# Two expert tiles taken out of the loop and run during the routing of a shared MLP and expert chain

**Profile.** One profiled execution on the slowest core, in us unless ns is written; L12 is line 12 of the kernel. 1 busy time (PEld: TensorE's weight loads), 2 busy tenths in 40 slices (PEclk: granted clock), 3 DMA queues, 4 the chain that ended last, 5 costly groups with the idle time before them and its releaser, 6 DMA issues.

```text
span 546.4 us, 9205 instructions
## 1 busy us (share of the span) xinstructions
PE 523.8 (96%) x3027; PEld 434.2 (79%) x3028; DVE 269.7 (49%) x407; ACT 204.3 (37%) x334; POOL 75.5 (14%) x79
## 2 busy tenths in 40 slices
PE   8999999999999999999999957999999999999994
PEld 8887888888888788888878846888888888778883
DVE  7676544443322222323222487948357657883231
ACT  2445444433322222322222472545253728752210
POOL 8860000000000000000000005122112122222000
PEclk9999999999999999999999976999999999999998
DMA  8973332312000000600031046947337365951000
GB/s 332 383 274 101 113 115 78 115 40 77 1 0 2 0 1 0 230 0 0 1 113 40 6 150 216 311 181 261 120 108 269 137 245 181 345 177 44 20 19 2
DMA packets 26061, 65.68 MB, mean 120 GB/s; under 512 B 3183, under 2 KB 3183, under 8 KB 26034
## 3 DMA queue, kind: packets, MB, share of 16 engines
q1 hardware_dynamic: 23250, 57.20, 30.0%
q0 software_dynamic: 2640, 7.61, 3.8%
q10 hardware_dynamic: 144, 0.52, 0.3%
HBM read 59.02 MB, written 7.34 MB: 121 GB/s over the span
## 4 chain that ended last, share of the span: by engine, by line
PE 89%; DVE 4%; DMA 2%; POOL 2%; issue 1%; ACT 1%; DVEq 0%; SPq 0%; ACTq 0%; POOLq 0%
PE bank L964 24%; PE bank L1049 24%; PE bank L1186 16%; PE bank L1173 14%; PE bank L938 4%; PE bank L1012 2%; PE bank L949 2%; DMA qk_t<-in_qk_cols 2%; DVE wexp L889 1%; PE bank L1059 1%; PE bank L1002 1%; PE bank L1024 1%; DVE wexp L728 1%; POOL le_mat L374 0%; ACT wexp L520 0%
## 5 line engine op out<-in xcount | busy, mean ns | idle before, releaser
L964 PE MATMUL bank<-x,win 128*128 (+1 forms) x576 | 139.2, 392 | 0.0
L1049 PE MATMUL bank<-wout,hsplit 128*128 128x512 f32 x576 | 137.4, 389 | 0.0
L1049 PEld LDWEIGHTS bank<-wout,hsplit 128*128 128x128 f32 x576 | 108.1, 188 | 22.4
L964 PEld LDWEIGHTS bank<-x,win 128*128 128x128 f32 x576 | 107.2, 188 | 22.7 <-issue 0.3
L1186 PE MATMUL bank<-wexp,h2T 128*128 x384 | 96.0, 399 | 2.7 <-DVE h2T L894 2.7
L1173 PE MATMUL bank<-wexp,xsT 128*128 x384 | 94.8, 396 | 0.0
L1186 PEld LDWEIGHTS bank<-wexp,h2T 128*128 128x128 f32 x384 | 70.1, 188 | 16.2 <-issue 3.4
L1173 PEld LDWEIGHTS bank<-wexp,xsT 128*128 128x128 f32 x384 | 71.2, 189 | 14.3 <-issue 0.2
L743 DVE TENSOR_TENSOR hsplit<-sq_h,hsplit 128x512 fp32r<-128x512 f32 x48 | 33.2, 692 | 83.2 <-ACT hsplit L537 83.1
L738 DVE TENSOR_TENSOR sq_h<-bank,relu_h 128x512 f32<-128x512 f32 x48 | 33.2, 691 | 79.7 <-ACT relu_h L528 79.7
L889 DVE TENSOR_TENSOR wexp<-raw_e,wexp 128x1024 f32 x56 | 65.2, 1219 | 5.8 <-ACT wexp L520 5.8
(11 more groups left out here) (146 smaller groups left out, 370.6 us busy)
## 6 DMA issues: line engine op xcount, KB each, us to landing
raw_e<-in_moe_w SPq DMA_DIRECT2D x64, 512.0 KB, 4.8
kv_n<-in_kv_rows SPq DMA_DIRECT2D x12, 512.0 KB, 7.3
qk_t<-in_qk_cols SPq DMA_DIRECT2D x11, 512.0 KB, 7.3
raw_in<-in_moe_w_in SPq DMA_DIRECT2D x16, 256.0 KB, 2.9
raw_out<-in_moe_w_out SPq DMA_DIRECT2D x16, 256.0 KB, 2.6
x_rows<-y_sb SPq DMA_DIRECT2D x12, 256.0 KB, 2.1
qk_t<-in_qk_cols ACTq DMA_DIRECT2D x1, 512.0 KB, 3.6
xs<-x_rows,slot_tok POOLq DMA_INDIRECT x17, 5.2
```

Of the source, the lines that this page charges most:

```text
L964: last = nc.tensor.matmul(bank[kt % 2][:, :], win[:, a, j, kt * P:(kt + 1) * P], x[:, blk, c, j, :], start=(j == 0 and (a, c) == THREE[0]) ...
L1049: last = nc.tensor.matmul(bank[4 + r][:, :], hsplit[:, kt % 2, a, r * P:(r + 1) * P], wout[:, c, kt, :], start=(kt == 0 and (a, c) == THRE ...
```

**Timings so far.**

| what | value |
|---|---|
| time, median of three runs | 547.6 us (547.58 to 548.06) |
| the profiled execution's own time / its span | 548.07 us / 546.4 us |
| TensorE busy, mean granted clock | 96% of the span, 0.981 |
| VectorE / ScalarE / GpSimd busy | 49% / 37% / 14% |
| chain that ended last | TensorE 89%, VectorE 4%, DMA 2%, GpSimd 2%, issue 1%, ScalarE 1% |
| shared MLP, up (L964) and down (L1049) products | 576 each, 139.2 and 137.4 us busy |
| expert tiles, up (L1173) and down (L1186) products | 384 each, 94.8 and 96.0 us busy |
| splitting expert weights in the loop, low part on VectorE (L889) | 56 times, 1219 ns each |
| splitting expert weights, high part on ScalarE (L520) | 56 times, 1050 ns each |

**Computes.**

```python
# attention: B=2, H=8, S=768, D=64, in blocks of 64 -> x of 1536 x 512
x = attn_out.transpose(0, 2, 1, 3).reshape(1536, 512)
h = np.maximum(x @ w_in, 0.0)            # shared MLP, 512 -> 2048 -> 512
x = h * h @ w_out
logits = x @ w_gate                      # routing over 8 experts
e_idx = np.argmax(logits, axis=1)
gate_w = softmax(logits)[range(N), e_idx]
eom = 1.0 / (1.0 + np.exp(-(x @ w_output_gate)))
for e in range(8):                       # 512 -> 1024 -> 512
    mask = e_idx == e
    h = np.maximum(x[mask] @ w1[e], 0.0)
    out[mask] = gate_w[mask, None] * eom[mask, e, None] * (h @ w2[e])
```

**Modification.** The shared MLP is no longer a loop over its blocks: each is written out. The rows of blocks 0 and 1 are also stored to a second array in memory. During the last block, the tokens of blocks 0 and 1 (eight tiles) are routed by themselves: up to 128 tokens of expert 0 and up to 128 of expert 1 are ranked, and their tokens, rows and scales put in a small table, by which GpSimd gathers two tiles. In the same block the weights of experts 0 and 1 are loaded through four buffers and split, each piece over the part of the shared weights that is used up; the shared weights are laid out by step for that. The logits of a block are made earlier in the next one. After the last block TensorE runs the two tiles, and between their parts the transposes, the logits, the ranks and the token table of all tokens. The tokens that went early are taken out of the counts and positions, and the loop runs what remains, starting with expert 0 again. The loop's weight splitting starts with expert 2. ScalarE no longer makes a part of the slot table; VectorE makes it all. The short TensorE products that only kept the clock up around the routing are gone. The core of the diff:

```diff
+    EARLY = 2
+    MINT = NT - EARLY
     PIECES = 8
     PW = (J * F2 + K2 * DM) // PIECES
-    assert B * D == P and J == PAIRS and U * B == BT and NC % U == 0 and H == E and BW == 512
+    KP = PW // DM
+    EARLY_PIECES = [(0, 0), (0, 1)]
+    for i in range(PIECES - 2):
+        EARLY_PIECES += [(1, i), (0, i + 2)]
+    EARLY_PIECES += [(1, PIECES - 2), (1, PIECES - 1)]
+
+    def early_count(e, i):
+        return EARLY_PIECES.index((e, i)) + 1
+
...
+                if blk < EB:
+                    n = BT * blk + r
+                    sp.dma_start(early_dram[n * P:(n + 1) * P, :], y_sb[:, r, :]).then_inc(early_rows, 16)
+
...
+            for i in range(4, PIECES):
+                sp.sem_inc(raw_e_in[i], 64)
+            for blk in range(EB):
                 for r in range(BT):
                     store_rows(blk, r)
 
+            for n, (e, i) in enumerate(EARLY_PIECES):
+                if n < 4:
+                    sp.wait_ge(up_mm, KT * EB)
+                else:
+                    sp.wait_ge(elo, n - 3)
+                load_piece(e, i, n % 4)
+            for r in range(BT):
+                store_rows(EB, r)
             for i in range(PIECES):
-                sp.wait_ge(logit_mm, i // (PIECES // (NB - 1)) + 1)
-                load_piece(0, i)
-            for r in range(BT):
-                store_rows(NB - 1, r)
-            for i in range(PIECES):
-                sp.wait_ge(elo, i + 1)
-                load_piece(1, i)
-            with sp.Fori(2, E) as e:
+                if i < 4:
+                    sp.wait_ge(elo, PIECES + i + 5)
+                elif i < 6:
+                    sp.wait_ge(logit_mm, NB)
+                else:
+                    sp.wait_ge(scales_ok, 1)
+                load_piece(2, i, i)
...
+            def scatter(t, tile, tok):
+                pool.wait_ge(e_y, tile + 1)
+                pool.indirect_dma_start(out=out, out_offset=bass.IndirectOffsetOnAxis(tok, 0),
+                                        in_=y2[:, t % 2, :], in_offset=None, bounds_check=N - 1,
+                                        oob_is_err=False).then_inc(tile_out[t % 2], 16)
+
+            pool.wait_ge(early_ok, 1)
+            pool.wait_ge(init_out, 32)
+            pool.wait_ge(early_rows, 16 * ET)
+            for t in range(EARLY):
+                pool.indirect_dma_start(out=xs_early[:, t, :], out_offset=None, in_=early_dram,
+                                        in_offset=bass.IndirectOffsetOnAxis(early_row[:, t:t + 1], 0)
+                                        ).then_inc(xe_in[t], 16)
+            scatter(0, 0, early_tok[:, 0:1])
+
             pool.wait_ge(slots_ok, 1)
-            pool.wait_ge(init_out, 16)
             pool.wait_ge(rows_out, 16 * NT)
-
             for t in range(RING):
                 gather(t)
+            scatter(1, 1, early_tok[:, 1:2])
...
+            def split_early(e, i):
+
+                n = early_count(e, i) - 1
+                act.wait_ge(raw_e_in[n % 4], 16 * (n // 4 + 1))
+                if e == 0:
+                    act.wait_ge(up_mm, KT * EB + 2 * i + 2)
+                elif i < PIECES - 1:
+                    act.wait_ge(down_mm, (KT - 1) * EB + 2 * i + 2)
+                else:
+                    act.wait_ge(y_mm, NT)
+                nc.scalar.copy(wexp[:, e, i, 0, :], raw_e[n % 4][:, :]).then_inc(ehi, 1)
...
+                    if last:
+                        if kt == 6:
+                            shifted_exp(0, ET, 1)
+                        if kt == 7:
+                            gate_exp(0, ET, 1)
+                        if kt == 14:
+                            act.wait_ge(xs_tr, 1)
+                            nc.scalar.copy(xsT[:, 0], heads(3)).then_inc(xsThi_ok, 1)
+                        if kt % 2 == 1:
+                            split_early(0, kt // 2)
+                        elif kt >= 4:
+                            split_early(1, kt // 2 - 2)
...
+            def early_slots():
+
+                dve.wait_ge(early_rank, 1)
+                link(nc.vector.tensor_tensor(own_terms[:, :, :], early_ranks[:, 0:ET, 0:EARLY], early_mine, ALU.mult))
+                link(nc.vector.tensor_reduce(own_rank[:, :], own_terms[:, :, :], AX.X, ALU.add))
+                for n in range(ET):
+                    nc.vector.tensor_scalar(in_slot_e[:, n, :], slot_iota[:, :], own_rank[:, n:n + 1], None, ALU.is_equal)
+                nc.vector.tensor_tensor(early_in[:, :, 0, :], early_mine,
+                                        tok_tile[:, 0:ET].unsqueeze(2).broadcast_to([P, ET, EARLY]), ALU.mult)
+                nc.vector.tensor_scalar(early_in[:, :, 1, :], early_mine, tok_part[:, 0:1], None, ALU.mult)
+                nc.vector.tensor_tensor(early_in[:, :, 2, :], early_mine,
+                                        row_tile[:, :].unsqueeze(2).broadcast_to([P, ET, EARLY]), ALU.mult)
+                for part in range(3):
+                    ins = nc.vector.tensor_tensor(early_in[:, :, 3 + part, :], early_mine,
+                                                  scale_parts[:, part, 0:ET].unsqueeze(2).broadcast_to([P, ET, EARLY]), ALU.mult)
+                ins.then_inc(early_tabs, 1)
+
+            def early_moved():
+
+                link(nc.vector.tensor_scalar(moved[:, 0:EARLY], early_ranks[:, ET, 0:EARLY], float(P), None, ALU.min))
+                nc.vector.tensor_tensor(thresholds[:, :, :], per_expert(full_tiles, E, NT),
+                                        moved[:, :].unsqueeze(2).broadcast_to([P, E, NT]), ALU.add)
+                nc.vector.tensor_scalar(start_terms[:, :, E], moved[:, :], -1.0, None, ALU.mult)
+                nc.vector.tensor_reduce(own_any[:, :], early_mine, AX.X, ALU.add)
+                link(nc.vector.tensor_scalar(own_flag[:, :], own_rank[:, :], float(P), float(-8 * N), ALU.is_lt, ALU.mult))
+                link(nc.vector.tensor_tensor(t_pos[:, 0:ET, E], own_flag[:, :], own_any[:, :], ALU.mult))
+
+            def early_result():
+                dve.wait_ge(early_slot, 1)
+                parts = bank[2][:, 0:6 * EARLY].rearrange("p (c e) -> p e c", c=6)
+                nc.vector.tensor_reduce(early_scale[:, :], parts[:, :, 3:6], AX.X, ALU.add)
+                nc.vector.tensor_reduce(row_sum[:, :], parts[:, :, 1:3], AX.X, ALU.add)
+                link(nc.vector.tensor_reduce(tok_sum[:, :], parts[:, :, 0:2], AX.X, ALU.add))
+                nc.vector.tensor_scalar(early_row[:, :], row_sum[:, :], float(ET * P), None, ALU.add)
+                nc.vector.tensor_scalar(early_tok[:, :], tok_sum[:, :], float(N), None, ALU.add).then_inc(early_ok, 1)
+
...
+                    if last:
+                        if kt == 6:
+                            choose(0, ET, 1)
+                        if kt == 7:
+                            gate_terms(0, ET, 1)
+                        if kt == 8:
+                            early_scales()
+                        if kt == 9:
+                            early_slots()
+                        if kt == 10:
+                            early_moved()
+                        if kt == 12:
+                            early_result()
+                        if kt == 14:
+                            rows_lo(0, 3)
+                        if kt % 2 == 1:
+                            split_early(0, kt // 2)
+                        elif kt >= 4:
+                            split_early(1, kt // 2 - 2)
...
+            hidden_lo(0, 0)
+            relu_half(0)
+            split_early(1, PIECES - 1)
+            rows_lo(1, XS)
+            hidden_lo(1, 0)
+            block_logits(EB, 7)
+            dve.wait_ge(rows_out, 16 * NT)
+            choose(ET, NT, 2)
+            sums = gate_terms(ET, NT, 2)
+            late = slice(ET, NT)
...
+            result(0, 0, early_scale[:, 0:1])
+            hidden_lo(0, 1)
+            relu_half(1)
+            dve.wait_ge(slot_mm, 1)
+            nc.vector.tensor_scalar(slot_tok[:, :], bank[7][:, 0:NTAB], float(N), None, ALU.add).then_inc(slots_ok, 1)
+            hidden_lo(1, 1)
...
+            result(1, 1, early_scale[:, 1:2])
+            rows_lo(EARLY, XS)
...
+            def ranks(bk, tiles, done):
+
+                width = (tiles + 1) * E
+                nc.tensor.matmul(bank[bk][:, 0:width], tri[:, :], onehot_b[:, 0:tiles + 1, :].rearrange("p t e -> p (t e)"),
+                                 start=True, stop=False, skip_group_check=True)
+                for n in range(tiles):
+                    last = nc.tensor.matmul(bank[bk][:, (n + 1) * E:width].rearrange("p (t e) -> p t e", e=E), ones[:, :],
+                                            onehot_b[:, n:n + 1, :].broadcast_to([P, tiles - n, E]),
+                                            start=False, stop=(n == tiles - 1), skip_group_check=True)
+                last.then_inc(done, 1)
+
+            def early_table():
+                pe.wait_ge(early_tabs, 1)
+                for n in range(ET):
```

(262 more changed lines are left out.)

491 lines of the change are left out of this document (242 added, 249 removed).

**Outcome.** The kernel now needs 2.6% less time.

The changed kernel takes 533.32 us (median of four runs, 532.55 to 534.52) against 547.76 us before on the same chip: a ratio of 0.9738, 95% interval 0.9719 to 0.9757, so 14.4 us less. The prediction was 535.0 us, between 531 and 540.

The account below looks back on a forecast made before the run. TensorE bounds the kernel except in the gap before the expert tiles; the 48.7 us stretch becomes about 35.5, 13 less, about 1 us is given back, net about 12.6: 535.0 us, range 531 to 540.

Parts of the forecast that it names:

- The gap before: Between last shared product and expert tiles, TensorE waits for VectorE's routing chain and the gather: worth 24.07 us.
- two tiles of 12.33 us: Two of sixteen expert tiles move into the gap, putting 24.66 us of TensorE work there.
- About 7 us of other TensorE work: Between last shared product and loop: transposes (0.45 us each), logits (1.69 us for twelve products), ranks and tables.
- The routing was said not to hide wholly: VectorE also splits hidden rows: table some 25 us behind last shared product, gathered rows at 31, 3 to 4 us waiting.
- In all the stretch was put at 35.5 us: From last shared product to the loop, 48.7 us up to the same point of work becomes about 35.5, 13 less.
- About 1 us was to be given back in the last shared block: Early ranks, the early table and one more transpose run on TensorE in that block, costing about 1 us.
- No weight piece stalled it: Last shared block: split weight pieces fit the product steps' slack; on the other side, late ones stall some 2 us.
- Both early tiles were taken to leave fourteen: Fourteen tiles should stay in the loop; a part filled early tile would need one more there, 12.33 us.
- The clock, 0.50 to 0.66 in the old gap: Rival from the experiments: the low clock is what the gap cost; holding it up gives 541 us or less; no chance given.
- The early weights: Rival from the experiments: first expert's weights ready at loop start give much of the gain, at most 541 us; no chance given.

**Why the prediction was right.**

The main cause of the 14.4 us is overlap: TensorE runs two expert tiles in the time in which it had waited for VectorE's routing. With everything else of the change kept (early routing, early weights), but no tile run early, and with fillers (short products on the identity matrix, put into TensorE's waits) that hold the clock at 1.00, the kernel took 548.18 us, as much as before (ratio 1.0009); running two tiles there and fourteen in the loop takes 533.32, or 14.9 us less. So two tiles, 24.7 us of products, cost the stretch some 10 us of time.

- *The gap before was taken as worth 24.07 us, and two tiles of 12.33 us as what moves into it.* This held. The stretch from the last shared product to the loop, counted to the same point of work, was 48.73 us; after, it is 32.96 us: from 315.82 to 348.78, which is the second loop tile's start at 361.11 less 12.33.
- *About 7 us of other TensorE work was put into that stretch.* It was 4.96: 1.74 transposes of the last rows, 1.85 logits, 0.36 for their way back, 0.40 ranks, 0.61 token table. The tiles with their transposes took 25.09 us, 24.66 were put.
- *The routing was said not to hide wholly, with 3 to 4 us of waiting for gathered rows, their split and the loop's start.* The step failed in part: the table came 23.7 us behind the last shared product (25 predicted), and the first gathered rows were there by 28.9 us (31 predicted), while TensorE had work until 30.0. The gather cost nothing. What stayed, 2.65 us, is the last scaling, the split of the gathered rows and the loop's start, 0.75, 0.61 and 1.26 us in the chain; the loop's first 18 products then took 4.40 us in place of 4.08, 0.3 more. In all the stretch was put at 35.5 us and took 33.0.
- *About 1 us was to be given back in the last shared block.* It was 1.12 us in that block, and the last shared product ends 1.40 us later. The busy times of the block (TensorE, its weight loads, VectorE, ScalarE, GpSimd, clock, DMA share, GB/s), before and after, show that TensorE waits for nothing there: VectorE's busy time rises from 28.49 to 50.85 us and ScalarE's from 25.87 to 38.07, and the slack of the product steps holds it, as predicted. No weight piece stalled it.

```profile
222.97:314.42 91.45, 91.45 (x414) 74.72 (x414) 28.49 (x41) 25.87 (x42) 0.00 (x0) 1.00 0.16 58
223.25:315.82 92.57, 92.57 (x436) 75.48 (x435) 50.85 (x101) 38.07 (x57) 2.80 (x2) 1.00 0.35 120
```

- *Both early tiles were taken to leave fourteen.* They did.

So 15.77 us less in the stretch and 1.40 us more ahead of it give 14.37; the spans differ by 14.7, and the remaining 0.3 us lie in the loop; 0.1 of them are shorter waits for split hidden rows (2.4 us before, 2.3 after), and the rest stays open.

The prediction's own terms do not quite add up: 48.7 - 35.5 - 1 gives 12.2 us less, where it states 12.6; by its terms it would have been 535.4. Against the 12.2, the other TensorE work came out 2.0 us smaller and the loop's start about 0.9 us (the gather that hid), while the two tiles and what was given back came out 0.4 us larger each. So the mechanism was right, and the time came out lower mainly because the routing work of TensorE had been put too high.

Which part of the routing the tiles hide was measured too. With the two tiles put behind the token table, so that they cover only the gather and the last tables, the kernel took 546.07 us. Running them up to the table and not behind it is thus worth 12.7 us: 9.7 us of TensorE's waits for VectorE and ScalarE, and 2.9 us because products ran in part at half the clock, 1.3 behind these waits and 1.6 at the loop's start.

Two other readings were tried and fell. The clock, 0.50 to 0.66 in the old gap: fillers that kept it at 1.00 in the kernel before brought 1.2 us (546.53). The early weights: alone, with the clock kept up, they leave the time where it was (548.18). They do shorten the way from the table to the loop's first product (counted back from the second tile), which took 10.5 us in the kernel before, 9.4 with the fillers alone and 7.6 with both; but in that run the last shared block ends 1.1 us later, and the table comes 15.4 us behind it in place of 13.6. They are a condition of the early tiles, not a gain by themselves.

The Trainium skill says in Perfetto Trace Analysis, under Optimization Strategies, that when the matmul engine is idle waiting for others, the engines that block it should be optimized. In this case the gain came another way: the blocking chain got longer, its table 23.7 us behind the last product in place of 13.6, and the kernel 14.4 us faster, because TensorE had other work.

**What to carry to other kernels.**

When a stage that ends in a table (routing, sorting, a gather) makes the matmul engine wait, look for matmul work whose inputs can be had before the stage: here part of the tokens could be routed a block earlier, in the slack of two engines that were busy 31% and 28% of that block. Size it by adding up what the matmul engine must do in the stretch; while that sum is longer than the chain, the chain may even grow. Take the length of a filler product from the trace before using it: fillers that outlast the waits become the path (101 of them made the kernel here 7.1 us slower), and 45 that mostly fitted brought 1.2 us.

**What the runs showed of the hardware.**

- The granted clock stands at one of two levels where a stretch is uniform, 1.00 or 0.50 (2.4 or 1.2 GHz). With no tile run early and TensorE mostly idle in the gap, the clock was at 0.50 when the loop began, and its first 18 up products took 6.50 us; with fillers in the waits the clock stayed at 1.00, and they took 4.41. The Trainium skill, TensorE: Matmul & The Clock Gate, Part 1, gives the same two states; the trace agrees.
- With the tiles behind the table the clock fell even after a pause as short as the loop's start, 1.79 us without a product: the 18 products that followed took 5.96 us, where the changed kernel's took 4.40 behind a pause of 1.75 us. Why one fell and the other didn't was not tried.
- A short 128 x 128 identity product in float32 is two records in the trace and 0.23 us at the full clock (28 of them in 6.36 us).
